# Decay tables built on the chip by DVE instead of loaded, in a retention, soft-MoE and MLP kernel

## What was changed

The two tables are no longer loaded. A table `tabs` of 192 columns (a 128x128 mask of zeros and ones, gamma^(2^k) for k = 0 to 6 and a first column, for each of 8 heads) is loaded in ScalarE's queue. DVE makes `rowtab` (8 heads x 128 columns, scale * gamma^(t+1)) by a copy of one column and seven multiplications, each twice as wide as the one before and each waiting for it; then `dmask` by eight products of 128x128, one a head, of `rowtab`, `ktab` and the mask. ScalarE copies `rowtab` into `qtab` in two parts. The constants are split: the scales (`ktab`, `stab`) behind `tabs` in ScalarE's queue, the rest (identity, ones) with phi behind the first rows in the queue of the loads. The zeros that TensorE multiplies go from 10 and 9 to 9 and 7.

```diff
+        rowtab = at("rowtab", [H, P], base + 8 * SLOT + 8192)
+        tabs = at("tabs", [T_ALL], base + 8 * SLOT + 14336)
...
             sp.dma_start(ring[0][:, 0:1024], qkv[0][:, 0:1024]).then_inc(qkv_in[0], 16)
-            sp.dma_start(dmask[:], decay).then_inc(decay_in, 16)
             sp.dma_start(ring[0][:, 1024:QKV], qkv[0][:, 1024:QKV]).then_inc(kv_in[0], 16)
             sp.dma_start(ring[1][:, 0:1024], qkv[1][:, 0:1024]).then_inc(qkv_in[1], 16)
-            sp.dma_start(qtab[:], qtab_d).then_inc(qtab_in, 16)
-            sp.dma_start(ring[1][:, 1024:QKV], qkv[1][:, 1024:QKV]).then_inc(kv_in[1], 16)
+            sp.dma_start(small[:, 0:C_KT], small_d).then_inc(const_in, 16)
             for j in range(2):
                 for c in range(2):
                     sp.dma_start(phis[64 * c:64 * c + 64, 2 * j:2 * j + 2, :],
                                  phi[64 * j:64 * j + 64, 2 * c:2 * c + 2, :]).then_inc(phi_in, 16)
+            sp.dma_start(ring[1][:, 1024:QKV], qkv[1][:, 1024:QKV]).then_inc(kv_in[1], 16)
             load(2)
...
                 if g == 1:
-                    pool.wait_ge(qtab_in, 16)
+                    pool.wait_ge(qtab_ready, 2)
...
-            keep_clock(10, zeros)
+            keep_clock(9, zeros)
             scores(0)
-            keep_clock(9, zeros, to=7)
+            keep_clock(7, zeros, to=7)
...
-            act.dma_start(small[:], small_d).then_inc(small_in, 16)
+            act.dma_start(tabs[:], tabs_d).then_inc(tabs_in, 16)
+            act.dma_start(small[:, C_KT:C_ALL], scales_d).then_inc(small_in, 16)
...
+            act.wait_ge(rowtab_step, T_BITS + 1)
+            for j in range(2):
+                r = slice(64 * j, 64 * j + 64)
+                copy(qtab[r], rowtab[r].rearrange("p (q j) t -> p j q t", j=2)[:, j]).then_inc(qtab_ready, 1)
...
-            dve.wait_ge(decay_in, 16)
+            dve.wait_ge(tabs_in, 16)
+            first = tabs[:, T_G + T_BITS * H:T_ALL]
+            nc.vector.tensor_copy(rowtab[:, :, 0:1], first.unsqueeze(2)).then_inc(rowtab_step, 1)
+            for k in range(T_BITS):
+                n = 2 ** k
+                by = tabs[:, T_G + k * H:T_G + k * H + H]
+                dve.wait_ge(rowtab_step, k + 1)
+                nc.vector.tensor_tensor(rowtab[:, :, n:2 * n], rowtab[:, :, 0:n], by.unsqueeze(2).broadcast_to([P, H, n]),
+                                        ALU.mult).then_inc(rowtab_step, 1)
+            dve.wait_ge(rowtab_step, T_BITS + 1)
+            dve.wait_ge(small_in, 16)
+            for j in range(2):
+                for p in range(PAIRS):
+                    h = 2 * p + j
+                    nc.vector.scalar_tensor_tensor(out=dmask[:, j, p, :], in0=rowtab[:, h, :], scalar=ktab[:, 0, h:h + 1],
+                                                   in1=tabs[:, 0:P], op0=ALU.mult, op1=ALU.mult).then_inc(dmask_ready, 1)
...
                 for j in range(2):
+                    if g == 0:
+                        dve.wait_ge(dmask_ready, PAIRS * (j + 1))
                     dve.wait_ge(scores_ready, 2 * g + j + 1)
```

More of the change, by code:

```diff
@@ L63 @@
 C_ALL = C_ST + (CH - 1) * PAIRS
+T_G, T_BITS = P, 7
+T_ALL = T_G + (T_BITS + 1) * H
 DN = (CH + 1) * SLOTS + 1
@@ L75, in needed, with build @@
     return not isinstance(value, int) or value > 0
-def build(nc, qkv, phi, w1, w2, w_in, w_out, decay, qtab_d, small_d, out):
+def build(nc, qkv, phi, w1, w2, w_in, w_out, tabs_d, scales_d, small_d, out):
     with ExitStack() as ctx:
@@ L183, in build @@
         kv_in = [sem("kv_in0"), sem("kv_in1")]
-        decay_in = sem("decay_in")
+        tabs_in = sem("tabs_in")
+        rowtab_step = sem("rowtab_step")
+        dmask_ready = sem("dmask_ready")
+        qtab_ready = sem("qtab_ready")
         small_in = sem("small_in")
-        qtab_in = sem("qtab_in")
+        const_in = sem("const_in")
         phi_in = sem("phi_in")
@@ L592, in step @@
                 if g == 1:
-                    pe.wait_ge(small_in, 16)
+                    pe.wait_ge(const_in, 16)
                     pe.wait_ge(phi_in, 64)
@@ L1156, in running_max @@
             def running_max(b):
+                if b == 0:
+                    dve.wait_ge(const_in, 16)
                 dve.wait_ge(tmaxT_done, b + 1)
@@ L1430, in constants @@
     s, t = np.arange(P)[:, None], np.arange(P)[None, :]
-    decay = np.zeros((P, 2, PAIRS, P))
-    qtab = np.zeros((P, PAIRS, P))
-    small = np.zeros((P, C_ALL))
+    tabs = np.zeros((P, T_ALL))
+    scales = np.zeros((P, C_ALL - C_KT))
+    small = np.zeros((P, C_KT))
     small[:, C_ID:C_ID + P] = np.eye(P)
@@ L1437, in constants @@
     small[:, C_R:C_R + P] = np.tile(np.eye(SLOTS), (4, 4))
+    tabs[:, 0:P] = t >= s
     for h in range(H):
         p, j = divmod(h, 2)
-        decay[:, j, p, :] = np.where(t >= s, scale * gamma[h] ** np.maximum(t - s, 0), 0.0)
-        qtab[64 * j:64 * j + 64, p, :] = scale * gamma[h] ** (np.arange(P) + 1.0)
+        tabs[:, T_G + T_BITS * H + h] = scale * gamma[h]
+        for k in range(T_BITS):
+            tabs[:, T_G + k * H + h] = gamma[h] ** 2.0 ** k
         for c in range(CH):
-            small[:, C_KT + c * H + h] = gamma[h] ** -(P * c + np.arange(P) + 1.0)
+            scales[:, c * H + h] = gamma[h] ** -(P * c + np.arange(P) + 1.0)
         for c in range(CH - 1):
-            small[64 * j:64 * j + 64, C_ST + c * PAIRS + p] = gamma[h] ** (P * (c + 1.0))
-    return [a.astype(np.float32) for a in (decay, qtab, small)]
+            scales[64 * j:64 * j + 64, CH * H + c * PAIRS + p] = gamma[h] ** (P * (c + 1.0))
+    return [a.astype(np.float32) for a in (tabs, scales, small)]
 def kernel(q, k, v, moe_phi, moe_w1, moe_w2, moe2_w_in, moe2_w_out):
```

## What the kernel has to compute

```python
gamma = 1.0 - 2.0 ** (-5.0 - np.arange(H, dtype=np.float32))
for t in range(S):
    state = gamma[None, :, None, None] * state + np.einsum('bhd,bhe->bhde', k[:, :, t], v[:, :, t])
    y[:, :, t] = scale * np.einsum('bhd,bhde->bhe', q[:, :, t], state)
...
logits = x @ phi                     # softmax over tokens, then over slots
slot_out[e] = np.maximum(slot_input[e] @ w1[e], 0.0) @ w2[e]
x = c @ slot_out
...
h = x @ w_in
out = (h * (1.0 / (1.0 + np.exp(-1.702 * h)))) @ w_out
```

## The kernel as it stood

| | before |
|---|---|
| median of 3 runs | 445.61 us |
| profiled execution: time, span | 444.94 us, 443.1 us |
| TensorE busy | 431.6 us (97%) |
| DVE busy | 247.5 us (56%) |
| ScalarE busy | 215.6 us (49%) |
| GpSimd busy | 248.7 us (56%) |
| chain that ended last | PE 82%, DMA 9%, DVE 6% |
| HBM read | 67.16 MB |

### One profiled run, no edit

How to read it: one execution, slowest core, us unless ns; L and a number is a source line. 1 busy time by engine, 2 the same in 40 slices (tenths; PEclk the granted TensorE clock), 3 DMA queues, 4 the chain that set the end, 5 groups by cost and what they waited for, 6 DMA issues and landing times.

```text
span 443.1 us, 10518 instructions
## 1 busy us (share of the span) xinstructions
PE 431.6 (97%) x4336; PEld 375.3 (85%) x4336; DVE 247.5 (56%) x442; ACT 215.6 (49%) x428; POOL 248.7 (56%) x316
## 2 busy tenths in 40 slices
PE   8899998999999999999999999999999999999995
PEld 8688886887733266787899999999999999999995
DVE  1435545546561067899474646464646464656563
ACT  1234343343323057776566565656565656565651
POOL 2544434253010004997588686868686868686860
PEclk9999999999999999999999999999999999999999
DMA  8999999998999996000010101010101010101011
GB/s 295 408 414 405 408 388 419 361 420 319 336 422 424 415 413 245 1 24 24 12 39 1 47 3 49 1 47 2 49 1 47 2 49 1 48 1 49 2 49 48
DMA packets 15200, 74.14 MB, mean 167 GB/s; under 512 B 1968, under 2 KB 2096, under 8 KB 8496
## 3 DMA queue, kind: packets, MB, share of 16 engines
q1 hardware_dynamic: 15008, 73.21, 41.4%
q10 hardware_dynamic: 144, 0.25, 0.2%
HBM read 67.16 MB, written 6.29 MB: 166 GB/s over the span
## 4 chain that ended last, share of the span: by engine, by line
PE 82%; DMA 9%; DVE 6%; SPq 2%; ACT 1%; issue 0%; DVEq 0%
PE bank L886 45%; PE bank L493 5%; PE bank L790 5%; DMA ring<-in_qkv_dram 5%; PE bank L521 5%; DMA w<-in_w_dram 4%; PE bank L812 3%; PE bank L546 3%; PE bank L871 3%; PE bank L507 2%; PE bank L694 2%; DVE glo L1332 2%; DVE wtlo L1327 2%; PE bank L536 2%; PE bank L555 2%; PE bank L644 1%
## 5 line engine op out<-in xcount | busy, mean ns | idle before, releaser
L1048 ACT ACTIVATE z<-bank 128x512 f32<-128x512 f32 x95 | 56.8, 598 | 97.0 <-PE bank L790 97.0
L946 ACT ACTIVATE ghi<-z 128x512 fp32r<-128x512 f32 (+2 forms) x177 | 93.5, 573 | 3.2 <-POOL z L465 2.5
L886 PE MATMUL bank<-wthi,glo 128*128 128x256 f32 x320 | 90.6, 283 | 0.0
L886 PE MATMUL bank<-wtlo,ghi 128*128 128x256 f32 x320 | 90.6, 283 | 0.0
L886 PE MATMUL bank<-wthi,ghi 128*128 128x256 f32 x320 | 90.6, 283 | 0.0
L1345 DVE TENSOR_TENSOR glo<-z,ghi 128x384 fp32r<-128x384 f32 x80 | 47.3, 591 | 77.1 <-POOL z L465 77.1
L462 POOL TENSOR_TENSOR z<-z 128x256 f32<-128x256 f32 x80 | 85.8, 1073 | 6.3
L886 PE MATMUL bank<-whi,ghi 128*128 128x256 f32 x240 | 67.9, 283 | 0.0
L886 PE MATMUL bank<-wlo,ghi 128*128 128x256 f32 x240 | 67.9, 283 | 0.0
L886 PE MATMUL bank<-whi,glo 128*128 128x256 f32 x240 | 67.9, 283 | 0.0
L460 POOL TENSOR_TENSOR z<-z 128x128 f32<-128x128 f32 x80 | 41.6, 520 | 46.5 <-ACT z L1048 45.6
(11 more groups left out here) (155 smaller groups left out, 711.7 us busy)
## 6 DMA issues: line engine op xcount, KB each, us to landing
ring<-in_qkv_dram SPq DMA_DIRECT2D x18, 1024.0 KB, 7.4
w1a<-in_w_dram SPq DMA_DIRECT2D x16, 1024.0 KB, 9.5
w<-in_w_dram SPq DMA_DIRECT2D x14, 1024.0 KB, 10.3
out_dram<-ot SPq DMA_DIRECT2D x24, 256.0 KB, 2.3
ring<-in_qkv_dram SPq DMA_DIRECT2D x8, 512.0 KB, 6.9
win<-in_w_in_dram SPq DMA_DIRECT2D x4, 1024.0 KB, 15.6
wraw<-in_w_out_dram SPq DMA_DIRECT2D x8, 512.0 KB, 16.9
w<-in_w_dram SPq DMA_DIRECT2D x4, 512.0 KB, 9.0
```

Of the source, the lines that this page charges most:

```text
L886: last = pe.matmul(to, left, right, start=(opens and f == 0 and i == 0), stop=(f == HP - 1 and i == 2), skip_group_check=True)
L946: return nc.scalar.activation(dst, src, ACT.Copy)
L1048: nc.scalar.activation(z[n % 4][:, 0:4, :].rearrange("p a t -> p (a t)"), bank[:, 0, :], ACT.Gelu_apprx_sigmoid).then_inc(gated, 1)
```

## A guess before measuring

Loads and TensorE together were taken to bound the first 155 us. Removing 1.75 us of waits, less a 0.8 us late start, put TensorE about 1 us ahead; a later wait made it 1.6: 444.0 us, range 442.8 to 446.0.

## Timing with the edit

New time over old: 1.0128, so slower.

The changed kernel takes 450.42 us (median of 4 runs, 448.79 to 454.86) where the one before takes 445.56 (444.92 to 446.48): ratio 1.0128, 95% interval 1.0092 to 1.0164. It is slower, by some 5 us.

The account below looks back on a forecast made before the run.

Parts of the forecast that it names:

- the decay table complete at 9.0 us: Start of the kernel, on DVE: the decay table is complete at 9.0 us, where it was complete at 8.74 before.
- the small table's landing at 4.0 us: Start of the loads: 96 KB should land at about 4.0 us, where constants of 242 KB landed 5.3 us after issue.
- 2.5 us for the copy and the doublings: DVE's row table: eight steps of 1,024 columns in all, at roughly 0.2 us each and 0.88 ns a column, 2.5 us.
- 2.5 for the products: DVE's decay table: eight products of 128x128 take another 2.5 us.
- first products 0.8 us late: TensorE, after the first scores: probabilities complete at 10.3 us, where they were used at 9.48, start its first products about 0.8 us late.
- The load for tile 4 issued at 12 us, before the queue drains at 14: Load queue: this load follows the first state sum, at about 12 us, before the queue has drained at about 14 us.
- The gain of 1.6 us: Whole kernel: TensorE about 1 us ahead at 20 us, the rest from a later wait, some 1.6 us in all.
- TensorE's waits for rows: TensorE up to 20 us: earlier loads remove 1.75 us of waits for rows of tiles 2 and 3, counted from 0.
- a later 1.3 us: TensorE after 20 us: its 1.3 us wait for rows gives the rest of the gain, up to the transfer time saved.
- the 1.66 us of transfers saved: Load queue: net 688 KB less to load, 1.66 us at 415 GB/s, if the queue does not run dry.
- The way to a slower kernel: Start of the kernel: small table lands at 6 us, first products 2.7 us late, queue and TensorE idle, lower clock, 447 us.
- the outcome "slower": Whole kernel: chance 0.12 of slower, against 0.55 for faster by over 0.3% and 0.33 for within 0.3%.

## Review

### Why the prediction was wrong

The forecast was 444.0 us, 1.6 faster, with a range up to 446.0; measured were 450.42.

**The main cause.** The kernel is slower because the decay table is finished at 12.66 us, so that TensorE's first products with the probabilities start at 14.00 us instead of 9.48; and 2.5 of those 4.5 us come from GpSimd, which scales keys and queries just while DVE builds the table. With GpSimd held back until the table was done, and nothing else changed, the last doubling took 0.69 us instead of 1.42, the eight products 2.19 instead of 3.98, the first products started at 11.48, and the kernel took 447.24 us instead of 450.42. With TensorE kept busy until then as well it took 445.88, as before the change (ratio 1.0001, 0.9984 to 1.0019). With the decay table loaded again, the products that make it left out and the rest as changed it took 444.96.

**The step that failed: the decay table complete at 9.0 us.** It was the sum of the small table's landing at 4.0 us, 2.5 us for the copy and the doublings and 2.5 for the products, and from it followed first products 0.8 us late. DVE's own speed was judged well: with GpSimd held back, the copy and the seven doublings took 2.6 us (5.32 to 7.91) and the products 2.19. Two terms were off. The small table landed at 5.3 us, not at 4.0: 40% of the bytes came hardly sooner than the 242 KB of constants, which took 5.3 us from their issue where the 96 KB took 4.6. And nothing was put down for the other engine at work, 2.5 us (0.73 in the last doubling, 1.79 in the products). The 0.8 us of the forecast, 1.3 for the landing and 2.5 for GpSimd make 4.6, where the first products came 4.5 us late. No run moved the landing by itself; its 1.3 us are read from the trace. The durations for the sum were taken from multiplies that read one operand from PSUM; those were not held up beside GpSimd (a pair took 1.28 to 1.29 us with it and without), and so showed nothing of it.

The Trainium skill has this: GPSIMD Engine Reference, section Specifications, says that GpSimd shares SBUF interfaces with VectorE and contends with DVE instructions that have two SBUF inputs. The trace agrees: the doubling of 128x512 took 1.42 us beside GpSimd and 0.69 alone, and the pair of multiplies with one input in PSUM kept its 1.28 us.

**TensorE's first products 0.8 us late, and nothing put down for the clock.** They were 4.5 us late, and the idle stretch of 4.9 us brought a price of its own: the granted clock was 0.50 from 14.1 to 17.5 us, the first products took 1.91 us instead of 1.09. With zeros multiplied through the stretch the clock stayed at 1.00 and the scores of tile 3 (counted from 0) started 1.66 us earlier, at 20.97 instead of 22.63; the whole then took 449.19 us, a difference that is within the spread of the runs. The Trainium skill, TensorE: Matmul & The Clock Gate, section What's actually happening, puts it as "the default state is throttled, and activity releases the throttle"; the trace agrees, with 0.50 granted behind the idle stretch and 1.00 where zeros filled it.

**The load for tile 4 issued at 12 us, before the queue drains at 14.** The queue did drain at about 14 us, as estimated, but the load was issued at about 17, since it waits for the first state sum, which waits for the late products. From 15 to 17 us the queue moved 16 GB/s where it had moved over 400. By 30 us it was 4.1 us behind the one before, with what no longer has to be loaded counted in; that is close to the delay which stayed to the end (5.0 us of span). Late TensorE and empty queue come together here and were not told apart.

**The gain of 1.6 us.** It was to come from TensorE's waits for rows: 1.75 us of them up to 20 us, which earlier loads would remove, and then a part of a later 1.3 us. The early ones did go, but with TensorE later by more than they were worth, so no run shows that the earlier loads removed them; and the gain needed first products nearly on time. Even with GpSimd held back and the clock kept they came at 11.56 us, 2.1 late. That used up those waits, and the queue ran short enough to lose the 1.66 us of transfers saved (0.2 us behind at 30 us by the count of bytes). The time was then that of before. That the short queue took the gain is worked out from the bytes, not tested.

**The way to a slower kernel** was named as a small table landing at 6 us, with an idle TensorE, a lower clock and an empty queue behind it, at 447 us. What follows a late table came as it said, but larger: the first products were 4.5 us late and not 2.7, and the time was 450.42. Of the lateness, the landing (at 5.3) was the smaller part and GpSimd the larger, which was not named; and the outcome "slower" was given a chance of only 0.12.

### What to carry to other kernels

A table made on the chip is paid for not in the engine's time but in when it is ready: add up landing, chain and products to the first instruction that needs it, and compare that with when the load would have landed. For each DVE instruction in such a chain with two inputs in SBUF, look at what GpSimd does in the same microseconds; holding GpSimd's work back, which had slack here, gave 3.2 us of 450. And where loads are issued on the progress of the consumer, a late start drains the queue, and the time saved by fewer bytes can be lost in it; here the bytes say so, and no run tested it alone.

### What the runs showed of the hardware that was not expected

A DVE instruction with two SBUF inputs that starts while GpSimd works was not slowed in proportion here; it looks held until GpSimd's instruction ends. A product of 128x128 that takes 0.34 us alone took 1.35 us and ended 0.15 us after GpSimd's instruction, the next long one 1.12 us, ending 0.14 us after; the last doubling ended 0.55 us after, of the 0.69 us that it takes alone. A DVE instruction that was already running when GpSimd began kept its time: the doubling of 256 columns, begun at 6.76 us beside a scaling of keys begun at 6.78, took 424 ns, as it did with GpSimd held back. So it seems to matter which starts first. GpSimd was slowed less: its scaling of queries, begun while a product ran, took 1.43 us and 1.27 undisturbed, its first scaling of keys, begun while that doubling ran, 1.31 and 1.04.

A load of 96 KB at the start of the program landed 4.6 us after its issue, and one of 34 KB behind it in the same queue 5.5 us after, beside larger loads in the other queue; the 242 KB of the kernel before took 5.3 us. Among these three the size did not set the landing.
